# Both heads of a query block as one step: order of maxima, thresholds, exponentials and copies in an attention stage

## The edit

The two units of a step are now taken together. VectorE does both maxima, then both thresholdings of the same step; the threshold of both is made by ScalarE instead of VectorE; ScalarE does the exponentials of a step ahead of the copy of the step before's second part; TensorE makes the scores of step i+1 between `turn_second(i-1)` and `turn_first(i)`, and weighs the values of step i-1 behind it. The steps whose turns are taken in the tail are two instead of three. Bank and column rotations follow.

```diff
--- before.py
+++ after.py
@@ -31,7 +31,7 @@
 Q_START = [0, 128, 256, 384, 448]
 QB = len(Q_START)
 STEPS = PAIRS * QB
-LAST_TURNS = STEPS - 3
+LAST_TURNS = STEPS - 2
 UNITS = 2 * QB
 PAD = 4
 SPAD = S + PAD
@@ -152,14 +152,14 @@
         return split[:, hd % 6, 1, HALF:S]
 
     def col_of(n):
-        return (n + 1) % 6
+        return n % 6
 
     def scores(n):
         return psum[:, 2 * (n % 3):2 * (n % 3) + 2, 0:HALF]
 
     def value_bank(m):
 
-        return 2 * ((2 * m + 1) % 3) if m < LAST_TURNS else O_BANK
+        return 2 * (2 * m % 3) if m < LAST_TURNS - 1 else O_BANK
 
     def load_first_keys(engine, a, h):
         engine.dma_start(first_k[D * h:D * h + D, a], qk[a, h, :, S:S + HALF]).then_inc(first_k_in[a], 16)
@@ -194,7 +194,7 @@
             pe.wait_ge(v_in[pair % 3], 48 * (pair // 3 + 1))
         pe.wait_ge(t_evac, 2 * m + 2)
         if m < LAST_TURNS:
-            pe.wait_ge(probs_done, 2 * m + 5)
+            pe.wait_ge(probs_done, 2 * m + 4)
         else:
             pe.wait_ge(tail_evac, m - LAST_TURNS + 1)
         for kb in range(KM + 1):
@@ -353,7 +353,7 @@
                 until(pe, split_ready, 2 * pair + a - 1)
 
             until(pe, probs_done, n - 2)
-            if a:
+            if not a:
                 until(pe, o_evac, n // 2 - 2)
 
         def score_part(n, product, h):
@@ -451,24 +451,23 @@
         pe.wait_ge(ident_ready, 1)
         run_warm(20)
         score_rows(0)
-        for i in range(2):
-            run_warm(4)
-            score_rows(2 * i + 1)
-            run_warm(4)
+        run_warm(4)
+        score_rows(1)
+        run_warm(4)
+        for i in range(LAST_TURNS):
+            if i > 0:
+                turn_second(i - 1)
             score_rows(2 * i + 2)
-        turn_first(0)
-        for i in range(2, STEPS - 1):
-            turn_second(i - 2)
-            score_rows(2 * i + 1)
-            score_rows(2 * i + 2)
-            turn_first(i - 1)
-            weigh_values(pe, i - 2)
-
+            score_rows(2 * i + 3)
+            turn_first(i)
+            if i > 0:
+                weigh_values(pe, i - 1)
+
+        turn_second(LAST_TURNS - 1)
+        score_rows(2 * STEPS - 2)
         score_rows(2 * STEPS - 1)
         transpose_tokens(0)
         transpose_tokens(1)
-        transpose_main(STEPS - 3, 1)
-        transpose_tails(pe, STEPS - 3)
         transpose_tokens(2)
         transpose_tokens(3)
         transpose_main(STEPS - 2, 0)
@@ -498,6 +497,13 @@
             act.wait_ge(probs_done, 2 * m + 2)
             nc.scalar.activation(row_sum1[:, c:c + 2], row_sum[:, c:c + 2], ACT.Copy, bias=1e-9).then_inc(sum_done, 1)
 
+        def threshold(first, last):
+
+            cols = slice(col_of(first), col_of(last) + 1)
+            act.wait_ge(max_done, last + 1)
+            nc.scalar.activation(thresh[:, cols], neg_max[:, cols], ACT.Identity, scale=-1.0,
+                                 bias=neg_offset[:]).then_inc(thr_done, 1)
+
         def spread_inverse(m):
             c = 2 * (m % QB)
             act.wait_ge(inv_done, m + 1)
@@ -564,28 +570,30 @@
             act.wait_ge(u_sum, d + 1)
             nc.scalar.copy(high_part_of_u(d), u_cols(d)).then_inc(u_hi_done, 1)
 
-        exponent(0)
-        first_queries_high(2)
         for i in range(STEPS - 1):
+            exponent(2 * i)
+            if i == 0:
+                first_queries_high(2)
+            threshold(2 * i, 2 * i + 1)
             if i > 0:
-                guard_sums(i - 1)
-            if i > 1:
-                evac_second(i - 2)
+                spread_inverse(i - 1)
             exponent(2 * i + 1)
             if i > 0:
-                evac_first(i - 1)
-                spread_inverse(i - 1)
+                evac_second(i - 1)
+            guard_sums(i)
             if i % QB == QB - 1:
                 w1_high(i // QB)
-            exponent(2 * i + 2)
-
-        guard_sums(STEPS - 2)
+            if i == 0:
+                act.wait_ge(first_q_split[2], 1)
+            if i < LAST_TURNS:
+                evac_first(i)
+
+        exponent(2 * STEPS - 2)
+        threshold(2 * STEPS - 2, 2 * STEPS - 1)
         w1_high(PAIRS - 1)
         token_high(0)
         exponent(2 * STEPS - 1)
         token_high(1)
-        evac_main(STEPS - 3, 1)
-        evac_tails(act, STEPS - 3)
         guard_sums(STEPS - 1)
         token_high(2)
         evac_main(STEPS - 2, 0)
@@ -638,17 +646,10 @@
             nc.vector.tensor_reduce(neg_max[:, col_of(n):col_of(n) + 1], scores(n), AX.XY, ALU.max,
                                     negate=True).then_inc(max_done, 1)
 
-        def threshold(first, last):
-
-            cols = slice(col_of(first), col_of(last) + 1)
-            dve.wait_ge(max_done, last + 1)
-            nc.vector.tensor_scalar(thresh[:, cols], neg_max[:, cols], -1.0, neg_offset[:], ALU.mult, ALU.add
-                                    ).then_inc(thr_done, 1)
-
         def weights(n):
             m, c = n // 2, n % UNITS
             dve.wait_ge(exp_done, n + 1)
-            dve.wait_ge(thr_done, STEPS + 1 if n == 2 * STEPS - 1 else (n + 1) // 2 + 1)
+            dve.wait_ge(thr_done, n // 2 + 1)
 
             until(dve, t_ready, 2 * m - 4)
             nc.vector.scalar_tensor_tensor(
@@ -685,24 +686,22 @@
             u = x_t[:, d, PAD:PAD + CHUNK]
             nc.vector.tensor_tensor(u, psum[:, U_BANKS[d], 0:CHUNK], u, ALU.add).then_inc(u_sum, 1)
 
-        maximum(0)
-        threshold(0, 0)
-        first_queries_low(1)
-        weights(0)
         for i in range(STEPS - 1):
+            maximum(2 * i)
+            if i == 0:
+                first_queries_low(1)
+            else:
+                reciprocal_sums(i - 1)
             maximum(2 * i + 1)
-            if i > 0:
-                reciprocal_sums(i - 1)
-            maximum(2 * i + 2)
-            threshold(2 * i + 1, 2 * i + 2)
-            weights(2 * i + 1)
             if i > 1:
                 normalise(dve, i - 2)
-            weights(2 * i + 2)
+            weights(2 * i)
+            weights(2 * i + 1)
+
+        maximum(2 * STEPS - 2)
+        reciprocal_sums(STEPS - 2)
         maximum(2 * STEPS - 1)
-        threshold(2 * STEPS - 1, 2 * STEPS - 1)
-        reciprocal_sums(STEPS - 2)
-
+        weights(2 * STEPS - 2)
         token_low(0)
         weights(2 * STEPS - 1)
         token_low(1)
```

## What the kernel has to compute

```python
scores = scale * np.matmul(q, k.transpose(0, 1, 3, 2))
thresh = np.max(scores, axis=-1, keepdims=True) - tau
scores = np.where(scores >= thresh, scores, -1000000000.0)
scores = scores - np.max(scores, axis=-1, keepdims=True)
attn = np.exp(scores)
attn = attn / (np.sum(attn, axis=-1, keepdims=True) + 1e-09)
return np.matmul(attn, v).astype(np.float32)
...
h = xt @ U @ V                       # xt: the attention's output, tokens last
u = x + h.transpose(0, 2, 1)
ch = np.maximum(u @ w_ch1, 0.0) @ w_ch2
x = u + ch                           # then a gated product: sigmoid(conv(x)) * (x @ w_val) @ w_out
```

## Baseline

| | |
|---|---|
| median of 3 runs | 875.23 us (875.04 to 876.53) |
| the profiled execution: its time, its span | 876.79 us, 875.0 us |
| PE, PEld, DVE, ACT, POOL busy over the span | 90%, 85%, 56%, 42%, 42% |
| 20 to 345 us (attention): PE, DVE, ACT busy | 246.9, 298.7, 228.6 us of 325 |
| 360 to 875 us: PE, DVE, ACT busy | 512.3, 167.6, 121.3 us of 515 |
| mean granted TensorE clock | 0.994 |

### Its profile

How to read it: one execution, slowest core, us unless ns; L and a number is a source line. 1 busy time by engine, 2 the same in 40 slices (tenths; PEclk the granted TensorE clock), 3 DMA queues, 4 the chain that set the end, 5 groups by cost and what they waited for, 6 DMA issues and landing times.

```text
span 875.0 us, 19273 instructions
## 1 busy us (share of the span) xinstructions
PE 789.3 (90%) x7866; PEld 743.4 (85%) x7866; DVE 488.6 (56%) x1075; ACT 367.0 (42%) x783; POOL 368.8 (42%) x294
## 2 busy tenths in 40 slices
PE   7777777777777788999999999999999999999998
PEld 6666666666666667999999999999999999999887
DVE  7999999999999997433223132231322323357331
ACT  5667677676667676332112121121221112243331
POOL 6755555555555420006419073280723709229000
PEclk8999999999999999999999999999999999999999
DMA  5422222222222200210000000000000102122312
GB/s 141 122 67 68 68 69 68 68 79 68 68 68 78 77 26 25 84 63 1 28 1 4 24 1 28 1 28 2 1 28 1 52 1 61 67 82 80 111 64 73
DMA packets 28775, 44.76 MB, mean 51 GB/s; under 512 B 5457, under 2 KB 15505, under 8 KB 28689
## 3 DMA queue, kind: packets, MB, share of 16 engines
q1 hardware_dynamic: 25648, 38.61, 15.4%
q10 hardware_dynamic: 3040, 4.93, 1.6%
HBM read 34.09 MB, written 8.85 MB: 49 GB/s over the span
## 4 chain that ended last, share of the span: by engine, by line
PE 65%; DVE 22%; issue 7%; ACT 6%; DVEq 0%; POOL 0%; ACTq 0%; POOLq 0%
DVE neg_max L638 10%; PE psum L898 8%; PE psum L899 8%; PE psum L897 8%; PE psum L884 8%; PE psum L882 8%; PE psum L883 8%; DVE probs L654 6%; DVE thresh L645 4%; PE psum L365 3%; ACT exp_scores L493 2%; ACT probs_t L515 2%; PE psum L1186 2%; PE psum L1188 2%; PE psum L1204 2%
## 5 line engine op out<-in xcount | busy, mean ns | idle before, releaser
L1030 DVE SCALAR_TENSOR_TENSOR h_lo<-psum,h_hi 128x288 fp32r<-128x288 f32 x128 | 58.6, 458 | 243.9 <-ACT h_hi L951 243.9
L951 ACT ACTIVATE h_hi<-psum 128x288 fp32r<-128x288 f32 x128 | 52.7, 412 | 255.4 <-PE psum L884 254.4
L493 ACT ACTIVATE exp_scores<-psum,neg_max 128x576 f32<-128x576 f32 x160 | 119.5, 747 | 73.8 <-DVE neg_max L638 73.8
L884 PE MATMUL psum<-u_split,w_lo 128*128 128x288 f32 x508 | 150.4, 296 | 0.0
L882 PE MATMUL psum<-u_split,w_hi 128*128 128x288 f32 x508 | 150.2, 296 | 0.0
L883 PE MATMUL psum<-u_split,w_hi 128*128 128x288 f32 x508 | 150.0, 295 | 0.0
L654 DVE SCALAR_TENSOR_TENSOR probs<-psum,thresh,exp_scores 128x576 f32<-128x576 f32 x160 | 130.3, 816 | 16.8 <-ACT exp_scores L493 7.7
L365 PE MATMUL psum<-qk_split 64*128 64x288 f32 x640 | 87.3, 319 | 48.8 <-DVE x_t L217 47.2
L638 DVE TENSOR_REDUCE neg_max<-psum 128x1 f32<-128x576 f32 x160 | 118.5, 747 | 4.7 <-PE psum L365 1.4
L1104 POOL TENSOR_TENSOR conv<-x_t,cw 128x576 f32<-128x576 f32 x14 | 16.1, 1153 | 242.2 <-DVE x_t L1038 241.6
L365 PEld LDWEIGHTS psum<-qk_split 64*128 64x128 f32 x640 | 63.8, 188 | 58.3 <-DVE probs L654 49.3
(11 more groups left out here) (138 smaller groups left out, 1761.8 us busy)
## 6 DMA issues: line engine op xcount, KB each, us to landing
qk_raw<-in_qk SPq DMA_DIRECT2D x60, 216.0 KB, 3.4
out<-o_sb ACTq DMA_DIRECT2D x17, 256.0 KB, 2.0
v_main<-in_v SPq DMA_DIRECT2D x16, 256.0 KB, 3.5
w_stage<-in_w SPq DMA_DIRECT2D x16, 256.0 KB, 2.6
conv<-in_w SPq DMA_DIRECT2D x16, 256.0 KB, 2.6
conv_dram<-conv SPq DMA_DIRECT2D x7, 576.0 KB, 2.8
gates<-conv_dram SPq DMA_DIRECT2D x7, 576.0 KB, 3.7
w_val_stage<-in_w_val SPq DMA_DIRECT2D x4, 256.0 KB, 3.1
```

What stands on the lines that cost most here:

```text
L493: nc.scalar.activation(halves(e_sb[:, n % 2]), scores(n), ACT.Exp, bias=neg_max[:, col_of(n):col_of(n) + 1]).then_inc(exp_done, 1)
L884: mm = nc.tensor.matmul(out, w1_lo[:, cols], u_hi[:, half, d], start=False, stop=(d == DB - 1))
```

## Measured

Faster: a run takes 4.7% less time than it did.

The changed kernel takes 834.39 us (median of 4 runs, 834.01 to 834.74) against 875.88 us: a ratio of 0.9527, 95% interval 0.951 to 0.9543, or 41.5 us less. All of it was gained in the attention. VectorE's last normalising of the attention started at 306.49 us in the profile after and at 348.54 us in the one before, 42.05 us earlier, and the whole span shrank by 42.1 us (875.0 to 832.9).

What follows compares the result with a forecast made beforehand. VectorE was taken to bound the attention before the change, and ScalarE's loop to hold the step at 3.75 us after it. Saving 0.31 us in each of 78 steps, or 24 us, gave 851 us, range 839 to 867 us.

Steps and rivals of the forecast that it cites:

- VectorE sets the pace before the change: Attention, 60 to 320 us: VectorE bounds the 4.06 us step; maxima, thresholdings and threshold take 3.64 us of it.
- a step of 3.45 us: VectorE's step in the attention once the threshold and two short waits, about 0.6 us, leave it.
- the threshold costs VectorE 0.52 us: VectorE's threshold instruction in each attention step: 0.52 us, which the change takes off VectorE.
- ScalarE's loop, 3.73 us of durations, comes to 3.75 us: Attention step after the change: copies, first transposes, exponentials, threshold and spread total 3.73 us; step taken as 3.75 us.
- the normalising would wait a few tenths for the weighing: VectorE's normalising ahead of the thresholdings waits a few tenths, as the 1.09 us weighing stands behind TensorE's first transposes.
- the strongest way to the other side: ScalarE's loop without overlap, four hand-offs of a tenth or more: 4.15 us a step, about 882 us; chance of slower 0.09.

## Afterwards

### Why the prediction was wrong

In steps of five, the blocks of a pair of heads, by the starts of the thresholds:

| kernel (* one execution, work left out) | five steps, us | time, us |
|---|---|---|
| before | 20.47 | 875.9 |
| threshold alone moved to ScalarE, old order | 19.89 (20.50 where TensorE's granted clock was 0.93) | 870.3 |
| before, GpSimd's four instructions short * | 18.93 | 855.7 |
| new order alone, threshold on VectorE | 18.75 | 851.8 |
| new order alone, GpSimd's four instructions short * | 17.29 | 832.4 |
| the change: new order, threshold on ScalarE | 17.67 | 834.4 |

The prediction was 851 us, with 839 to 867 us as the range; the kernel took 834.4 us. The direction was right, the gain 41.5 us instead of 24, since a step fell by 0.50 us and not by 0.31. (Mean step, by the first and the last threshold: 325.1 / 80 = 4.06 us before, 281.4 / 79 = 3.56 us after.)

The main cause of the measured outcome is two things that had to come together. The new order lets VectorE run without gaps: with it alone, the threshold still on VectorE, the kernel took 851.8 us, 24.3 us less. And the threshold's move to ScalarE ends its collisions with GpSimd, at the price of a longer list of ScalarE: the other 17.4 us. Per five steps the order saves 1.72 us and the move 1.08 us more. An estimate splits the 1.08: with the new order, the threshold on VectorE and GpSimd's instructions short, steps without a collision were 3.32 to 3.39 us, or 16.8 us for five; so the collisions cost 1.95 us of the 18.75, and ScalarE's longer list takes 0.87 us of that back, 0.17 us a step. Alone, in the old order, that move brought 5.7 us (870.3 us), since VectorE then waited for ScalarE's threshold and for exponentials that stood behind threshold and copy in ScalarE's list (46.4 us of such waits from 60 to 320 us, 6.6 before). Reordered and moved, the two gains are 41.5 us where apart they sum to 30.0. (Two executions of the kernel with the move alone, at a mean granted clock of 0.998, took 868 us, with which the sum would be 32.)

**That VectorE sets the pace before the change: right.** VectorE was busy 240.9 of 260 us there. But the order was given no term. In the old order the first thresholding started 0.32 us behind the threshold's start and nothing filled that gap, while the normalising stood between the two thresholdings; in the new one, with the threshold left on VectorE, the normalising starts 0.16 us behind the threshold and fills the gap. So steps with an undisturbed threshold fell from 3.65 or 3.72 to 3.32 us, and the old order's step of 4.15 us, in which ScalarE copies weights, is 3.53 us in the changed kernel. The prediction looked for the gain in the threshold alone and left VectorE a step of 3.45 us; in the changed kernel VectorE's step of 3.54 us holds a wait of 0.30 us, so that its own work is 3.24 us.

**That the threshold costs VectorE 0.52 us: a mean, read as a cost.** It was 0.23 us in three steps of five, about 0.55 in one and 1.45 in one, where it ended with a GpSimd instruction that had begun before it (93.70 + 1.63 = 95.33 against 93.90 + 1.45 = 95.35 us). With GpSimd's instructions cut to 16 columns from the fourth pair of heads on, in the kernel before, the thresholds from 80 to 300 us were 0.23 us and the time 855.7 us instead of 876.1. The Trainium skill states this in SBUF — State Buffer, section "Who interferes with whom": VectorE's second pair of SBUF ports is GpSimd's only one, whoever issues first holds it for the whole instruction, and a `tensor_scalar` can run in a mode that uses both pairs. The trace agrees: all 32 thresholds of over 0.25 us in the kernel before end within 0.03 us of the end of a GpSimd instruction. That the threshold ran in such a mode no row shows. The page also says that instructions of VectorE with at most one SBUF input, outside those two-port modes, don't contend; the thresholdings, with one PSUM and one SBUF tensor, agree with it (802 to 819 ns for all 160 of them with the threshold on VectorE and GpSimd whole).

**That ScalarE's loop, 3.73 us of durations, comes to 3.75 us once hand-offs are added and overlapping starts taken off: the step that failed.** The loop was named rightly: copy of the second part of the transposed probabilities, first transposes of the next step on TensorE, copy of their first part, exponential, threshold, spread, exponential. Its durations in a full step add up to 0.80 + 0.46 + 0.59 + 0.75 + 0.29 + 0.29 + 0.75 = 3.93 us, more even than was said (the copies' 1.27 us was a mean that mixes shapes, and is 1.39 here; the threshold is 0.29 and not 0.2), and hand-offs to and from TensorE add 0.19 us. But five times ScalarE starts an independent instruction 0.10 to 0.12 us before the one ahead has ended, which takes off 0.55 us: 3.57 us, which is what the timeline has. The forecast let hand-offs and overlaps cancel but for 0.02 us; measured, they come to 0.19 less 0.55, or 0.36 us off in each step. The timeline of before already had these starts (an exponential of 0.74 us at 109.50 us, and the copy behind it at 110.14).

That this loop sets the step has three supports. With 16.7 us less TensorE work in the stage (two score products of three) nothing changed, 834.5 us, and the first transposes, which in the changed kernel follow the scores without a gap, then waited 0.17 us for ScalarE's copy: in that kernel the loop holds the step by itself. Its starts add up to the step. And with the threshold on VectorE and GpSimd's instructions short, steps fell to 3.32 to 3.39 us, some 0.2 us less, about the 0.19 us by which the threshold delays the spread on ScalarE, though VectorE, busy 220.0 of 224 us, was near its own limit there. No run shortened ScalarE's list and nothing else. In the changed kernel the last scores end only 0.04 us before the transposes start, so a second loop (weighing, normalising, thresholdings, scores) is about level, and it stays open what a shorter list of ScalarE alone would bring.

**That the normalising would wait a few tenths for the weighing: right, and not decisive.** The wait is 0.30 to 0.33 us in four steps of five. Moving the normalising to where it needn't wait doesn't help: with the normalising put behind the first thresholding the kernel took 866.6 us, since the next scores wait for it as well.

**That the strongest way to the other side was a loop with no overlap, 4.15 us a step: it didn't come**, for the overlaps above.

### What to carry to other kernels

When a small VectorE instruction of SBUF data runs beside GpSimd, look at its shortest, median and longest time before you use its mean: 0.23, 0.55 and 1.45 us were one instruction here, and the cure was another engine. Before moving an instruction to an idle engine, look at what stands behind it in that engine's list: the same move was worth 6 to 8 us in one order and 17 in the other. A loop over engines is summed by starts, not by durations, and an engine busy nine tenths of the time may still not be the limit; take load off it to see.

### What the runs showed of the hardware

- A VectorE `tensor_scalar` of 128x2 elements, 0.23 us by itself, took up to 1.45 us beside GpSimd and ended with GpSimd's instruction (95.35 and 95.33 us; with the threshold back on VectorE in the new order, 77.32 and 77.30 us). VectorE's reciprocal of 128x2 elements was never caught: 146 to 161 ns in all 80 instances with GpSimd whole.
- The same 128x2 threshold took 280 to 297 ns on ScalarE in all 80 steps.
- ScalarE starts its next independent instruction before the last one's profiled end: after 0.63 us of 0.75, 0.48 of 0.59, 0.19 of 0.29. Here a duration from the profile overstates what an instruction takes from such a list by about 0.1 us.
